# Moving one weight block's split, the attention bookkeeping of odd steps and some loads in a fused attention and two-layer MLP kernel

## The diff under test

The weight input block of unit 5, which both ScalarE and VectorE split in step 1, is split in step 2: on ScalarE behind the two readings of h and before the sine of unit 1, on VectorE behind the mish of unit 1. In steps 3, 5 and 7 VectorE makes own sums, mask and state update behind the first weight remainder, where it made them behind all of the step; in step 1 they stay ahead of the remainders. On SyncE the gap transfers of the first half of a group are issued behind the weight loads of their step.

```diff
-W1_STEPS = {1: [(OUT, 1), (IN, 4), (IN, 5)], 3: [(OUT, 2), (OUT, 3), (IN, 6)], 5: [(OUT, 4), (IN, 7), (OUT, 5)],
+W1_STEPS = {1: [(OUT, 1), (IN, 4)], 2: [(IN, 5)], 3: [(OUT, 2), (OUT, 3), (IN, 6)], 5: [(OUT, 4), (IN, 7), (OUT, 5)],
             7: [(OUT, 6), (OUT, 7)]}
...
                     if n + 2 < N_ITEMS:
                         load_chunk(n + 2)
-                    if n % 2:
-                        fill_gaps(sp, n // PER, n % PER // 2, heads=(0,))
+                    if n % PER == PER - 1:
+                        fill_gaps(sp, n // PER, 1, heads=(0,))
                 for j in range(next_w[0], len(HI_STEP)):
                     if HI_STEP[j - W_BUFS] <= V:
                         load_weights(j)
                         next_w[0] += 1
+                if n is not None and n % PER == 1:
+                    fill_gaps(sp, n // PER, 0, heads=(0,))
...
                     act.activation(h_sb[i], h_bank(V)[:, 0:2, :], ACT.Copy).then_inc(h_free, 1)
+                    if V == 2:
+                        weight_hi(next_w[0])
+                        next_w[0] += 1
...
-                for _ in W1_STEPS.get(V, []) + W2_STEPS.get(V, []):
+                for _ in (W1_STEPS.get(V, []) if V % 2 else []) + W2_STEPS.get(V, []):
...
                 if V % 2 and V < ALL:
-                    if V == 1:
-                        attention_after(V - 1)
-                    for _ in W1_STEPS.get(V, []):
+                    first = 0 if V == 1 else 1
+                    for n, _ in enumerate(W1_STEPS.get(V, [])):
+                        if n == first:
+                            attention_after(V - 1)
                         weight_lo(next_w[0])
                         next_w[0] += 1
-                    if V > 1:
+                    if not W1_STEPS.get(V, []):
                         attention_after(V - 1)
                 elif V <= ALL:
                     if V > 0:
                         mish(V - 1)
                     else:
                         mish(V)
+                        weight_lo(next_w[0])
+                        next_w[0] += 1
+                    if V == 2:
                         weight_lo(next_w[0])
                         next_w[0] += 1
```

## What the kernel has to compute

```python
def _attn_ref(r, k, v, w, u):
    state = np.zeros((B, H, D, D), dtype=np.float32)
    for t in range(S):
        kt, vt, rt = (k[:, :, t], v[:, :, t], r[:, :, t])
        cur = np.einsum('bhd,bhe->bhde', u[None] * kt, vt)
        y[:, :, t] = np.einsum('bhd,bhde->bhe', rt, state + cur)
        state = w[None, :, :, None] * state + np.einsum('bhd,bhe->bhde', kt, vt)
...
    h = x @ w_in          # first layer
    sp = np.where(h > 20.0, h, np.log1p(np.exp(np.minimum(h, 20.0))))
    return (h * np.tanh(sp)) @ w_out
...
    h = x @ w_in          # second layer
    g = np.where(h > 0.0, h, alpha * (np.exp(np.minimum(h, 0.0)) - 1.0))
    return g @ w_out
```

## Baseline

| what | value |
|---|---|
| time, median of 3 runs | 868.74 us (868.37 to 874.67) |
| the profiled execution's own time | 868.65 us |
| its span in the trace | 866.8 us |
| TensorE busy | 859.3 us (99%) |
| VectorE busy | 510.3 us (59%) |
| ScalarE busy | 384.1 us (44%) |
| GpSimd busy | 176.0 us (20%) |
| TensorE clock granted | 1.00 of full in every stretch read |
| chain that ended last | 95% TensorE, 3% VectorE, 1% ScalarE |

### One profiled run, no edit

One profiled execution on the slowest core, in us unless ns is written; L12 is line 12 of the kernel. 1 busy time (PEld: TensorE's weight loads), 2 busy tenths in 40 slices (PEclk: granted clock), 3 DMA queues, 4 the chain that ended last, 5 costly groups with the idle time before them and its releaser, 6 DMA issues.

```text
span 866.8 us, 14251 instructions
## 1 busy us (share of the span) xinstructions
PE 859.3 (99%) x6269; PEld 711.2 (82%) x6269; DVE 510.3 (59%) x518; ACT 384.1 (44%) x414; POOL 176.0 (20%) x112
## 2 busy tenths in 40 slices
PE   8999999999999999999999999999999999999998
PEld 7877888888888888888888888888888888888886
DVE  6798767776567766544458554554554454454443
ACT  5776775655666655666787221120220220220211
POOL 2763332443333443200235300000000000000000
PEclk9999999999999999999999999999999999999999
DMA  6554323212113212202222210100100000100100
GB/s 214 186 181 137 124 90 105 71 53 98 53 63 122 83 63 84 68 2 82 73 92 92 91 36 1 37 34 3 37 28 10 36 1 1 37 0 1 37 1 37
DMA packets 19056, 55.57 MB, mean 64 GB/s; under 512 B 2864, under 2 KB 4912, under 8 KB 18992
## 3 DMA queue, kind: packets, MB, share of 16 engines
q1 hardware_dynamic: 13968, 43.69, 15.1%
q10 hardware_dynamic: 5024, 10.95, 3.6%
HBM read 43.23 MB, written 9.44 MB: 61 GB/s over the span
## 4 chain that ended last, share of the span: by engine, by line
PE 95%; DVE 3%; ACT 1%; issue 0%; POOL 0%; DVEq 0%; POOLq 0%
PE y_ps L850 44%; PE h_ps L793 33%; PE a_ps L793 11%; PE a_ps L644 2%; PE a_ps L621 1%; PE a_ps L634 1%; PE h_ps L609 1%; PE y_ps L651 1%; DVE win_lo L1183 1%; DVE g_hi L1190 1%; DVE wout_lo L1183 0%; DVE mid L1199 0%; DVE g_lo L1192 0%; PE y_ps L664 0%; ACT tables L925 0%
## 5 line engine op out<-in xcount | busy, mean ns | idle before, releaser
L793 PE MATMUL h_ps<-x_split,win_hi 128*128 128x512 f32 (+1 forms) x864 | 265.7, 389 | 0.0
L850 PE MATMUL y_ps<-g_hi,wout_hi 128*128 128x512 f32 x576 | 224.3, 389 | 0.6 <-DVE g_lo L1192 0.6
L850 PE MATMUL y_ps<-g_lo,wout_hi 128*128 128x512 f32 x576 | 224.1, 389 | 0.0
L850 PE MATMUL y_ps<-g_hi,wout_lo 128*128 128x512 f32 x576 | 224.1, 389 | 0.0
L793 PEld LDWEIGHTS h_ps<-x_split,win_hi 128*128 128x128 f32 x864 | 159.8, 188 | 33.0 <-issue 0.2
L793 PE MATMUL h_ps<-x_split,win_lo 128*128 128x512 f32 (+1 forms) x432 | 166.8, 386 | 0.0
L1192 DVE TENSOR_TENSOR g_lo<-mid,g_hi 128x1024 fp32r<-128x1024 f32 x96 | 150.6, 1569 | 3.3
L1199 DVE TENSOR_TENSOR mid<-mid 128x1024 f32<-128x1024 f32 x48 | 58.6, 1221 | 131.9 <-ACT mid L969 131.9
L850 PEld LDWEIGHTS y_ps<-g_hi,wout_hi 128*128 128x128 f32 x576 | 108.1, 188 | 23.6 <-DVE g_lo L1192 1.0
L850 PEld LDWEIGHTS y_ps<-g_hi,wout_lo 128*128 128x128 f32 x576 | 108.1, 188 | 22.5
L850 PEld LDWEIGHTS y_ps<-g_lo,wout_hi 128*128 128x128 f32 x576 | 108.1, 188 | 22.3
(11 more groups left out here) (140 smaller groups left out, 831.2 us busy)
## 6 DMA issues: line engine op xcount, KB each, us to landing
att<-in_att SPq DMA_DIRECT2D x20, 584.0 KB, 5.7
att<-in_att SPq DMA_DIRECT2D x20, 512.0 KB, 3.8
w_raw<-in_w_in SPq DMA_DIRECT2D x16, 384.0 KB, 3.4
w_raw<-in_w_out SPq DMA_DIRECT2D x16, 384.0 KB, 3.1
x_dram<-mid ACTq DMA_DIRECT2D x6, 768.0 KB, 3.3
att<-x_dram SPq DMA_DIRECT2D x6, 768.0 KB, 4.4
out<-mid ACTq DMA_DIRECT2D x5, 768.0 KB, 3.9
mid<-in_first_T SPq DMA_DIRECT2D x2, 512.0 KB, 4.0
```

The lines of the kernel that those rows point to most:

```text
L793: m = nc.tensor.matmul(ps, a, b_, start=n == 0, stop=n == len(terms) - 1)
L850: m = nc.tensor.matmul(y_ps[:, o, :], a, b_, start=unit == 0 and t == 0 and j == 0, stop=unit == UNITS - 1 and t == 1 and j == 2, skip_gro ...
```

## Timing with the edit

About level: a run takes 0.31% less time than it did.

| | before | after |
|---|---|---|
| time, median of 20 executions each | 869.96 us (867.66 to 874.67) | 868.13 us (866.80 to 869.26) |
| mean of the same executions | 870.54 us | 868.15 us |
| ratio, 95% interval | | 0.9969 [0.9955, 0.9983] |
| profiled execution: time, span | 868.65, 866.8 us | 867.53, 865.7 us |
| TensorE busy | 859.3 us | 858.7 us |

The medians lie 1.83 us apart, the means 2.39 us, and the ratio stands for 2.7 us (1.5 to 3.9). The ends of the ranges tell more: the fastest executions differ by 0.9 us, the slowest by 5.4 us. Seven of the 20 of before lie above 871.9 us, none of the 20 of after does.

What follows compares the result with a forecast made beforehand. The prediction took TensorE to bound the kernel, busy 859.3 us of a span of 866.8, so only its idle time could be won: 868.74 - (0.62 + 1.33 = 1.95) = 866.8. It predicted 866.9 us, range 866.0 to 868.9.

Steps and rivals of the forecast that it cites:

- idle time of 0.62 + 1.33 us: TensorE's waits before the second product of unit 1 (0.62 us) and the attention item at 70.89 us (1.33 us).
- the sum: Both TensorE gaps were to go, 0.62 + 1.33 = 1.95 us, taking 868.74 us to 866.8.
- the 0.62 us goes: Before unit 1's second product: g_lo would end near 55.1 us in place of 56.88, removing TensorE's wait.
- over the 1.33 us that is wanted: Before the attention item at 70.89 us: the state update would end about 2.7 us earlier, more than the gap.
- 0.5 us comes back as a wait: Unit 2's output block remainder ends near 65.0 us, TensorE wants it at 64.4; 0.5 us returns if no operation shrinks.
- the moved remainder would shrink from 1.7 towards 0.95 us: On VectorE, the displaced weight remainder leaves a stretch where it takes 1.7 us, and was expected to shrink towards 0.95.
- The rival for a slower time: Moved remainders and weight copy delay the product in units 1 and 2, second gap kept: 1.5 us more, 870.2 us.
- 51.7 had been expected: On ScalarE, sigmoid and copy fill a 2.01 us transfer wait, so unit 1's sine ends near 51.7 us, not 53.62.

## Afterwards

### Why the prediction was right, and what it didn't see

**The main cause.** From 43 to 70 us VectorE works through its queue without a pause, and TensorE waits for what stands late in it. The change puts the state update, which the next attention item needs, ahead of two weight remainders that nothing needs soon. It ends at 66.9 us in place of 70.7, and the wait of 1.33 us goes. This order alone took the kernel from 869.25 to 868.21 us, while the weight block's move alone gave 869.69 us, and the whole change with the loads' old order gave 867.84 us, no worse than the 868.50 us of the whole change. What is won is 1.0 us in executions at the full TensorE clock, and another 1.3 us on the mean because executions at a lower clock, 27 of 92 before, are 1 of 44 after.

**Right: the bound and the level.** It was said that TensorE is busy 99% of the span, that only idle time of 0.62 + 1.33 us can be won, and that the time falls to 866.9 us with a range of 866.0 to 868.9. It was 868.13 us. The forecast is 1.2 us low because the three times it started from gave 868.74 us for the kernel before, and 20 gave 869.96. The medians moved by 1.83 us and 1.95 had been foretold; that these agree so well is luck in part, since only about 1.0 us is the effect that was reckoned with, and the rest comes from the clock, which the forecast doesn't have.

**Only half right: the sum.** The steps "the 0.62 us goes" and "over the 1.33 us that is wanted" add two gaps as if nothing else could end last. In executions at full clock the gain is about 1.0 us, not 1.95: over all sets, 65 such executions of the kernel before have a median of 869.13 us, 43 of the changed kernel 868.13. Three traces of the changed kernel show what comes back: 0.75 us ahead of the attention item of step 2 and 0.48 us inside that of step 4, or 1.07 us, or 1.29 us ahead of the second product of unit 2. The last was named as what could shorten the sum ("0.5 us comes back as a wait"), and then set aside because the moved remainder would shrink from 1.7 towards 0.95 us. It did shrink, to 0.95 us. But the waiting for GpSimd moved to another operation: a product of 1.22 us took 3.20 us, a copy of 0.75 us took 2.94. With the weight block moved alone, the gaps also fell by only 0.5 us, from 1.95 to 1.44 us: the 0.62 us went, and 0.92 us came back ahead of the second product of unit 2, behind a product that took 2.92 us.

**Not seen: what stretches the queue.** VectorE operations of the same shape take 0.69 or 2.78 us, 0.95 or 1.77 us, depending on whether GpSimd works on SBUF then. With GpSimd's work on two attention items cut to one column, the old order had no gap at all from 44 to 94 us and ran in 867.38 us beside 869.88. With the new order the cut kernel took 866.89 us; the twelve executions of each don't settle whether that 0.5 us is real. The long cast, in the trace of before, and the GpSimd operation beside it:
```profile
58.42 2.45 POOL L296 TENSOR_TENSOR att<-att,pow_kr 128x1024 f32<-128x1024 f32 x1 [5.60 <-DMA att<-in_att]
58.64 2.78 DVE L1190 CAST g_hi<-mid 128x1024 fp32r<-128x1024 f32 x1
```
And a reduction beside GpSimd, in the trace of after:
```profile
62.90 1.61 POOL L415 TENSOR_TENSOR att<-att,tables 128x384 f32<-128x384 f32 x1
63.56 0.54 DVE L1154 TENSOR_REDUCE diag<-att 128x8 f32<-128x384 f32 x1
```
The Trainium skill, page "SBUF — State Buffer", section "Who interferes with whom", says that VectorE and GpSimd share a port pair as an exclusive lock, and that of a cast that uses both pairs and a GpSimd operation the one issued later "fully blocks". By that rule the traces agree: the cast that began 0.2 us behind a GpSimd operation of 2.45 us ended 0.6 us behind it, while a reduction, for which the page says that it never contends on this chip, kept its 0.54 us beside GpSimd.

**Not seen: the clock.** The other half of the difference isn't explained by the gaps at full clock. Of 92 executions of the kernel before, whose clocks are known, 27 had a mean granted TensorE clock of 0.998 or lower; their median is 873.6 us and none is under 871.9, while none of the other 65 is over 870.9. Of 44 of the changed kernel one is of that kind, with 871.4 us. 27 of 92 times 4.5 us is 1.3 us, and with the 1.0 us of the rest this makes the 2.3 us by which the means of all these executions differ (870.50 and 868.24). What such a drop can look like, the old order with one more VectorE operation of 1.21 us shows: TensorE idles 2.64 us, then the granted clock is 0.50 of full, that is 1.2 GHz in place of 2.4, for more than 3 us, and the attention item takes 3.4 us in place of 2.1. That kernel needs 873.76 us beside 869.88, and 10 of its 12 executions are at the lower clock. The same operation in the new order shows no cost (867.78 us, 0 of 12). The Trainium skill, page "TensorE: Matmul & The Clock Gate", section "What's actually happening", says that the throttled state is the default and activity releases it; by that rule, the trace agrees.

**What stays open.** No trace fell on an execution of the kernel before at the lower clock. That its second gap is longer in them is concluded from the added operation, not seen. Nor can that gap be the only source: one execution of 12 of the cut kernel in the old order, whose trace shows no gap, had a mean clock of 0.996, and so had two of 12 with the new order alone, one with the whole change and one with the loads put back. These five took 869.1 to 871.4 us, less than any of the 27. The 0.48 us inside an attention item has no releaser in the trace.

**The rival for a slower time** was that the remainder and the weight copy moved into the chain of units 1 and 2 lengthen it. ScalarE's copy filled a wait for a transfer, and the sine ended at 50.7 us, where 51.7 had been expected and 53.6 was measured before. The strongest case against the forecast thus had its sign wrong on ScalarE. On VectorE it showed up as the wait for the remainder of unit 2, 0.9 to 1.3 us in the traces that have it, and the second gap's 1.33 us outweighed that.

### What to carry to other kernels

When a full queue of one engine feeds a bound engine, gaps behind it are not to be added up: removing one can move the wait to another operation of the same queue, so ask for each consumer when its own operand comes ready, and put first what is wanted first. Slack ahead of a wait may be worth more than the gap in one trace says, where a longer gap in other executions costs the TensorE clock as well; read all times and their mean granted clocks, not only the median and one trace.

### What the runs showed of the hardware

- A gap of 2.64 us in TensorE's work was followed by 0.50 of the full granted clock for over 3 us; the attention item behind it took 3.4 us in place of 2.1. The executions of the kernel before came in two groups 4.5 us apart, 27 of 92 in the upper one; the one trace, from the lower group, shows gaps of 0.62 and 1.33 us.
- A predicated copy with two inputs in SBUF (0.75 us) took 2.94 us when it began 0.07 us behind a GpSimd operation of 2.40 us. The same kind of copy out of PSUM kept its 0.76 us beside GpSimd.
- Which VectorE operation is lengthened shifts with the moment at which GpSimd starts, and the trace names a transfer as what GpSimd waited for. GpSimd's first item began at 44.24 us in one trace of the changed kernel, where TensorE then waited 0.75 us at 49.8 us, and at 45.66 in another, without that wait. Its second item began at 58.21 us in the first trace and at 56.91 in the other, where TensorE waited 1.29 us at 65.6 us.
